# Attention: middle chunk of the values zero-padded to 128 rows, and the scaling of attention rows moved off VectorE

## The edit

The middle chunk of the values is kept twice (MID and MIDB), each with the other lane's 64 rows set to zero, so its matmuls contract over 128 rows as the others do; the values of a head come in six transfers instead of three. The turned-back sums go to another place in PSUM. For the eight normal units of a body ScalarE copies them to x unscaled (`take`), and GpSimd scales half a body at a time in x (`scale`); VectorE still scales the tail. The sum with 1e-9 and the reciprocal are done once per body on VectorE. TensorE's waits are changed to match.

```diff
-    OUT0 = 1536 + S // 2
+    OUT0 = OT0 + P
...
@@ sync: load(t)
-            sp.dma_start(vb[:, buf, 0:TPP, :], v_rows[t].rearrange("(c p) d -> p c d", p=P)).then_inc(v_in[buf], 16)
+            for lane, at_, first in ((0, 0, 0), (1, PAIRS + 1, DH)):
+                sp.dma_start(vb[:, buf, at_:at_ + PAIRS, :],
+                             v[t, lane, first:first + PAIRS * P].rearrange("(c p) d -> p c d", p=P)).then_inc(v_in[buf], 16)
+            sp.dma_start(vb[0:DH, buf, MID, :], v[t, 0, PAIRS * P:S]).then_inc(v_in[buf], 16)
+            sp.dma_start(vb[DH:P, buf, MIDB, :], v[t, 1, 0:DH]).then_inc(v_in[buf], 16)
...
@@ gpsimd
-        def row_sums(body, i):
-            g.wait_ge(masked, tiles_before(body, i) + LANES)
-            g.sem_inc(pool_passed, 1)
-            g.tensor_scalar(osum[:, i % 2, :], rsum[:, i % 2, :], 1e-9, None, ALU.add).then_inc(summed, 1)
+        def scale(n, h):
+            g.wait_ge(inverted, n + 1)
+            g.wait_ge(taken, NORMAL * n + PAIRS * (h + 1))
+            first = x_of(n * BODY + h * PAIRS)
+            rows = xf[:, first:first + TPP * XW].rearrange("p (t w) -> p t w", w=XW)
+            for lane in range(LANES):
+                t = rows[:, lane * (PAIRS + 1):lane * (PAIRS + 1) + PAIRS, 0:DH]
+                r = orec[:, n % 2, h * PAIRS:(h + 1) * PAIRS, lane].unsqueeze(2).to_broadcast([P, PAIRS, DH])
+                ins = g.tensor_tensor(t, t, r, ALU.mult)
+            ins.then_inc(scaled, 1)
...
@@ scalar
+        def take(body, i):
+            act.wait_ge(out_done, unit(body, i) + 1)
+            first = x_at(body, i)
+            dst = xf[:, first:first + (PAIRS + 2) * XW].rearrange("p (t w) -> p t w", w=XW)
+            act.activation(dst[:, 0:PAIRS + 2:PAIRS + 1, 0:DH],
+                           ps[:, OUT0:OUT0 + P].rearrange("p (t w) -> p t w", w=DH), ACT.Copy).then_inc(taken, 1)
...
                 copy_pt(b, i + 1, 1)
+                if not tail(i):
+                    take(b, i)
...
@@ tensor: scores, weighted
-            wait(pe, normed, unit(body, i) - 3)
...
+            wait(pe, taken, normal_before(u))
+            wait(pe, tail_normed, tails_before(u))
...
                         k = c + lane * (PAIRS + 1) if c < PAIRS else MID
-                        rows = slice(0, P) if c < PAIRS else to
-                        m = pe.matmul(ps[to, OT0:OT0 + P], vb[rows, st, k, :], pt[rows, i % 2, k * P:(k + 1) * P],
+                        w = k if c < PAIRS else (MID, MIDB)[lane]
+                        m = pe.matmul(ps[to, OT0:OT0 + P], vb[:, st, w, :], pt[:, i % 2, k * P:(k + 1) * P],
                                       start=c == 0, stop=c == PAIRS)
...
@@ vector
-        def invert(body, i):
-            dve.wait_ge(summed, unit(body, i) + 1)
-            dve.reciprocal(orec[:, i % NREC, :], osum[:, i % 2, :]).then_inc(norm_chain, 1)
...
-                ins = dve.tensor_tensor(dst[:, 0:PAIRS + 2:PAIRS + 1, 0:DH], o[:, :, :],
-                                        orec[:, i % NREC, :].unsqueeze(2).to_broadcast([P, LANES, DH]), ALU.mult)
...
+        def add_sums(n):
+            dve.wait_ge(masked, LANES * BODY * (n + 1))
+            dve.tensor_scalar(osum[:, :, :], rsum[:, n % 2, :, :], 1e-9, None, ALU.add).then_inc(summed, 1)
+        def invert(n):
+            dve.wait_ge(summed, n + 1)
+            wait(dve, scaled, HEADS * (n - 1))
+            dve.reciprocal(orec[:, n % 2, :, :], osum[:, :, :]).then_inc(inverted, 1)
+        def norm_tail(n):
+            ...
```

More of the change, by code:

```diff
@@ L38 @@
 NUNIT = NBODY * BODY
-NREC = 6
 W2 = LANES * S
@@ L43 @@
 ODD = TPP + PAIRS
-NVB = ODD + 1
+MIDB = ODD + 1
+NVB = MIDB + 1
+NORMAL = BODY - 1
+VLOADS = 6 * 16
 N = B * S
@@ L106, in build @@
     ident = sb("ident", [P, P])
-    tri = sb("tri", [P, P])
     ones = sb("ones", [P, P])
@@ L114, in build @@
     thr = sb("thr", [P, 2, LANES])
-    rsum = sb("rsum", [P, 2, LANES])
-    osum = sb("osum", [P, 2, LANES])
-    orec = sb("orec", [P, NREC, LANES])
+    rsum = sb("rsum", [P, 2, BODY, LANES])
+    osum = sb("osum", [P, BODY, LANES])
+    orec = sb("orec", [P, 2, BODY, LANES])
     mtau = sb("mtau", [P, 1])
@@ L158, in build @@
     q_t = [None] * 2
+    tri = nc.alloc_sbuf_tensor_at("tri", [P, P], F32, offset=WB)
     kh = [nc.alloc_sbuf_tensor_at(f"kh{a}", [P, S], F32R, offset=WB + HALF + a * S * 4) for a in range(2)]
@@ L311, in build @@
     out_done = sem("out_done")
+    v_zero = sem("v_zero")
     summed = sem("summed")
-    norm_chain = sem("norm_chain")
-    normed = sem("normed")
+    inverted = sem("inverted")
+    taken = sem("taken")
+    scaled = sem("scaled")
+    tail_normed = sem("tail_normed")
     emb_in = sem("emb_in")
@@ L409, in tiles_before, with normal_before, tails_before, sums @@
         return LANES * unit(it, i)
-    assert ITER % 2 == 0 and ITER % NREC == 0
+    def normal_before(u):
+        return u // BODY * NORMAL + u % BODY
+    def tails_before(u):
+        return u // BODY
+    def sums(u):
+        return rsum[:, u // BODY % 2, u % BODY, :]
+    assert ITER % 2 == 0
     def x_at(it, i):
@@ L418, in x_at, with x_of @@
         return it * (BUFS * DH) + pair * (TPP * XW - D) + (h * HEADS + head) * DH + row * XW
+    def x_of(u):
+        return x_at(u // ITER, u % ITER)
     q_rows = qT.rearrange("t l d q -> t (l d) q")
@@ L439, in build, with bodies_of @@
     GS0 = 3328
-    def chunk_ready(k):
-        return BODY * (H // HEADS + k + 1)
+    def bodies_of(k):
+        return min(NBODY, H // HEADS + k + 1)
     def low_after(c):
@@ L530, in _ @@
         for b in range(1, NBODY):
-            sp.wait_ge(normed, b * BODY)
+            sp.wait_ge(pv_done, b * BODY)
             if b + 1 < NBODY:
@@ L536, in _ @@
             t0 = (b - 1) // (H // HEADS)
+            sp.wait_ge(scaled, HEADS * b)
+            sp.wait_ge(tail_normed, b)
             sp.dma_start(x_rows[:, t0 * TPP:(t0 + 1) * TPP, c0 * P:(c0 + 1) * P],
@@ L626, in attention @@
                         cast_qk(t)
-                row_sums(b, i)
+                g.wait_ge(masked, tiles_before(b, i) + LANES)
+                g.sem_inc(pool_passed, 1)
+                n = unit(b, i) // BODY - 1
+                if n >= 0 and i % BODY in (1, 3):
+                    scale(n, i % BODY // 2)
                 for t in range(STEPS):
@@ L689, in _ @@
             load_quarter(1, 1, i)
+        for h in range(HEADS):
+            scale(NBODY - 1, h)
         g.wait_ge(transposed, 2 * NUNIT)
@@ L880, in route_copy @@
             if n // RG == KD - 1 and (n - 2) // RG < KD - 1:
-                act.wait_ge(normed, NUNIT)
+                act.wait_ge(scaled, HEADS * NBODY)
+                act.wait_ge(tail_normed, NBODY)
                 act.dma_start(x_rows[:, NT - TPP:NT, D - P:D], x[:, NT - TPP:NT, D - P:D]).then_inc(x_stored, 16)
@@ L1079, in weighted @@
             if i % BODY % PAIRS == 0 and not tail(i):
-                pe.wait_ge(v_in[st], body * 48 + 48)
+                pe.wait_ge(v_in[st], (body + 1) * VLOADS)
+            if u == 0:
+                pe.wait_ge(v_zero, 4)
             pe.wait_ge(pt_ready, 2 * u + 2)
+            wait(pe, taken, normal_before(u))
+            wait(pe, tail_normed, tails_before(u))
             if tail(i):
@@ L1089, in weighted @@
                             k = c + t * (PAIRS + 1) if c < PAIRS else MID
-                            w = (k if own else XTRA + c) if c < PAIRS else MID if own else ODD
-                            rows = slice(0, P) if c < PAIRS else to
+                            w = (k if own else XTRA + c) if c < PAIRS else (MID, MIDB)[t] if own else ODD
                             q0 = k * P + half * DH
-                            m = pe.matmul(ps[to, OT0 + half * DH:OT0 + half * DH + DH], vb[rows, st + t, w, :],
-                                          pt[rows, i % 2, q0:q0 + DH], start=c == 0, stop=c == PAIRS)
+                            m = pe.matmul(ps[to, OT0 + half * DH:OT0 + half * DH + DH], vb[:, st + t, w, :],
+                                          pt[:, i % 2, q0:q0 + DH], start=c == 0, stop=c == PAIRS)
             else:
@@ L1107, in t_part @@
             k = n // RG
-            pe.wait_ge(normed, min(NUNIT, chunk_ready(k)))
+            pe.wait_ge(scaled, HEADS * bodies_of(k))
+            pe.wait_ge(tail_normed, bodies_of(k))
             if n < 3:
@@ L1118, in t_part, with turn_back @@
             tr.then_inc(xr_t, 1)
-        def turn_back(body, i, last):
+        def turn_back(body, i):
             u = unit(body, i)
-            if last and i + 3 >= ITER:
-                pe.wait_ge(normed, u)
             pe.wait_ge(ot_ready, u + 1)
@@ L1134, in attention @@
                     t_part(i + 3 - ITER)
-                turn_back(b, i, last)
+                turn_back(b, i)
                 if not (last and i + 2 >= ITER):
@@ L1368, in _ @@
         dve.memset(two[:, :], 2.0)
+        dve.memset(vb[DH:P, :, MID, :], 0.0).then_inc(v_zero, 1)
```

(43 more changed lines are left out.)

## What the kernel has to compute

```python
def _attn_ref(q, k, v, tau):            # q, k, v: (4, 8, 576, 64)
    scores = np.matmul(q, k.transpose(0, 1, 3, 2)) / np.sqrt(64)
    thresh = np.max(scores, axis=-1, keepdims=True) - tau
    scores = np.where(scores >= thresh, scores, -1000000000.0)
    attn = np.exp(scores - np.max(scores, axis=-1, keepdims=True))
    attn = attn / (np.sum(attn, axis=-1, keepdims=True) + 1e-09)
    return np.matmul(attn, v)

def reference(...):
    x = attn_out.transpose(0, 2, 1, 3).reshape(2304, 512)
    x = _moe_ref(x, ...)     # top-1 of 8 experts: route by cosine, relu(x @ w1[e]) @ w2[e], gated
    return _moe2_ref(x, ...) # h = x @ w_in; (h * tanh(softplus(h))) @ w_out
```

## The kernel as it stood

| what | us |
|---|---|
| time, median of 3 executions (lowest to highest) | 1045.08 (1043.44 to 1045.23) |
| span of the profiled execution | 1044.0 |
| TensorE busy, whole span | 1016.4 (97%) |
| VectorE busy, whole span | 633.3 (61%) |
| from 100 to 140 us (attention): TensorE, VectorE, ScalarE, GpSimd busy | 39.95, 38.81, 30.55, 17.27 |
| from 60 to 260 us: TensorE's weight loads after an idle time with no releaser, ahead of the value matmuls (L1101) | 16.2 in 96 waits |
| granted TensorE clock, share of full, from 20 to 290 us | 1.00 |

### Profiler output for the unedited kernel

How to read it: one execution, slowest core, us unless ns; L and a number is a source line. 1 busy time by engine, 2 the same in 40 slices (tenths; PEclk the granted TensorE clock), 3 DMA queues, 4 the chain that set the end, 5 groups by cost and what they waited for, 6 DMA issues and landing times.

```text
span 1044.0 us, 21304 instructions
## 1 busy us (share of the span) xinstructions
PE 1016.4 (97%) x6926; PEld 858.2 (82%) x6926; DVE 633.3 (61%) x1556; ACT 502.8 (48%) x1020; POOL 558.0 (53%) x576
## 2 busy tenths in 40 slices
PE   9999999999949999999999999999999999999996
PEld 6777888787727888888888889999999999999995
DVE  7999999999763222222222227667666666666663
ACT  5777777777662222222222225455555545455542
POOL 2344343421437778985720727866556565565564
PEclk9999999999978999999999999999999999999998
DMA  9176544642436989996824646100100100000000
GB/s 252 44 210 193 164 127 137 170 123 84 154 112 189 285 281 361 346 338 220 276 85 182 184 144 196 42 31 31 31 1 31 31 20 29 11 30 0 11 21 30
DMA packets 101126, 135.95 MB, mean 130 GB/s; under 512 B 34800, under 2 KB 52464, under 8 KB 100528
## 3 DMA queue, kind: packets, MB, share of 16 engines
q1 hardware_dynamic: 72688, 66.54, 21.7%
q0 software_dynamic: 22336, 60.30, 18.3%
q10 hardware_dynamic: 6016, 7.96, 2.2%
HBM read 118.78 MB, written 16.00 MB: 129 GB/s over the span
## 4 chain that ended last, share of the span: by engine, by line
PE 76%; DVE 1%; ACT 1%; issue 1%; POOLq 0%; POOL 0%; DVEq 0%; ACTq 0%
PE ps L1215 22%; PE ps L1217 22%; PE ps L1216 22%; PE ps L1241 2%; PE ps L1101 2%; PE ps L1211 1%; PE ps L1053 1%; PE ps L1072 1%; PE ps L1290 1%; PE ps L1066 1%; PE ps L1117 1%; PE ps L1162 1%; ACT junk L898 1%; PE ps L1044 0%; PE ps L1126 0%
## 5 line engine op out<-in xcount | busy, mean ns | idle before, releaser
L656 POOL TENSOR_TENSOR wl<-stage,wh 128x512 fp32r<-128x512 f32 x128 | 162.0, 1295 | 29.5 <-DMA stage<-w 14.7
L775 POOL TENSOR_TENSOR mg<-mw,mr 128x384 f32<-128x384 f32 x96 | 117.3, 1222 | 73.6 <-DVE mr L1664 73.2
L833 ACT ACTIVATE ex<-sc,rmin 128x576 f32<-128x576 f32 x144 | 108.9, 776 | 68.3 <-DVE sc L1421 68.3
L781 POOL TENSOR_TENSOR gl<-mg,gh 128x384 fp32r<-128x384 f32 x96 | 98.6, 1027 | 79.2 <-ACT gh L977 78.2
L1215 PE MATMUL ps<-yth,winh 128*128 128x384 f32 x384 | 130.9, 341 | 0.0
L1217 PE MATMUL ps<-yth,winl 128*128 128x384 f32 x384 | 129.5, 337 | 0.0
L1216 PE MATMUL ps<-ytl,winh 128*128 128x384 f32 x384 | 128.8, 335 | 0.0
L1421 DVE TENSOR_SCALAR_CACHE_REDUCE sc<-ps,nscale 128x576 f32<-128x576 f32 x144 | 112.0, 815 | 7.3 <-PE ps L1053 3.3
L1441 DVE SCALAR_TENSOR_TENSOR pm<-sc,thr,ex 128x576 f32<-128x576 f32 x144 | 112.2, 816 | 2.7 <-issue 0.4
L1216 PE MATMUL ps<-woutl,gh 128*128 128x512 f32 x288 | 113.5, 394 | 0.0
L1215 PE MATMUL ps<-wouth,gh 128*128 128x512 f32 x288 | 113.0, 392 | 0.0
(11 more groups left out here) (207 smaller groups left out, 2405.3 us busy)
## 6 DMA issues: line engine op xcount, KB each, us to landing
stage<-w SPq DMA_DIRECT2D x128, 256.0 KB, 6.8
wh<-w POOLq DMA_DIRECT2D x32, 1024.0 KB, 8.2
y_dense<-yo ACTq DMA_DIRECT2D x25, 256.5 KB, 5.8
k_t<-kT SPq DMA_DIRECT2D x16, 288.0 KB, 4.2
vb<-v SPq DMA_DIRECT2D x16, 288.0 KB, 4.7
q_t<-qT SPq DMA_DIRECT2D x15, 288.0 KB, 3.6
stage<-w_in SPq DMA_DIRECT2D x16, 256.0 KB, 3.3
winh<-w_in POOLq DMA_DIRECT2D x1, 4096.0 KB, 13.6
```

The source lines that it names most:

```text
L656: g.tensor_tensor(dst, raw, src.bitcast(F32), ALU.subtract).then_inc(w_split, 1)
L775: g.tensor_tensor(mg[:, f % 2, :], mw[:, f % 2, :], mr[:, f % 2, :], ALU.mult).then_inc(g_done, 1)
L781: g.tensor_tensor(gl[:, f % 4, :], mg[:, f % 2, :], gh[:, f % 4, :].bitcast(F32), ALU.subtract).then_inc(gl_ready, 1)
L833: act.activation(ex[:, i % 2, t * S:(t + 1) * S], sc[:, i % 2, t * S:(t + 1) * S], ACT.Exp, bias=rmin[:, i % 2, t:t + 1], scale=-1.0).then ...
```

## A guess before measuring

TensorE was taken to set the pace in attention, with VectorE close behind. The terms 10 + 2.4 + 1.5 - 1 made 13 us less: 1032.5 us, 1026 to 1041 in 8 cases of 10, with a 0.87 chance of faster.

## Measured

About level: a run takes 0.26% more time than it did.

| kernel | median us | ratio to before, 95% interval |
|---|---|---|
| before (8 executions, 1043.34 to 1045.55) | 1044.49 | |
| changed (8 executions, 1046.94 to 1048.06) | 1047.40 | 1.0026 [1.0016, 1.0036] |

The change made the kernel slower by 2.9 us, where 13 us less was forecast. The spans of the profiled executions are 1044.0 us before and 1045.4 us after. The usual span of before is shorter: nine timed executions of it had spans of 1041.6 to 1043.5 us, median 1042.4, and the eight of the changed kernel 1045.1 to 1046.3. So the trace of before is an execution some 1.6 us longer than the middle one, and the two traces by themselves show less than the whole loss.

A forecast was written before the change was run, and what follows sets the result against it.

The forecast's parts named there:

- the later stages shift with it: Behind attention: the stages after it start earlier by the 13 us saved, with no change of their own counted.
- TensorE's saving per unit: Attention's value matmuls: 128-row loads in place of four 64-row loads save 0.16 us in each of 63 units, 10 us.
- For the tail 0.3 us was estimated: Attention's tails: two pairs of 64-row halves in 1.75 us; 0.3 us saved in eight tails makes 2.4 us.
- The tail on VectorE: Attention: TensorE's moments of waiting for masks or for the longer tail product go, an estimated 1.5 us.
- a wait of the value matmuls for ScalarE's copy: Slower case, chance 0.08 slower: the copy comes last; 0.1 us beyond the saving in each of 72 units gives 1052 us.
- VectorE's relief: Attention: VectorE loses the product into x and the 0.16 us reciprocal, together 0.37 us a unit, so TensorE stays the limit.
- The 1 us for more transfers of values: At the start: more transfers of values cost about 1 us, counted against the savings.

## Afterwards

### Why the forecast was wrong: right about TensorE's saving, wrong about VectorE's, and blind to an address

The prediction was 1032.5 us (1026 to 1041), faster; measured was 1047.4 us against 1044.5 us before, ratio 1.0026 [1.0016, 1.0036], slower.

**Main cause: x moved by 224 bytes.** The change took a 512-byte tile out from ahead of x and enlarged three others, so that the stationary operands that the experts and the dense block lay over x began at 32 bytes past a multiple of 64 instead of at a multiple of 64. The changed kernel with 224 unused bytes put back took 1039.3 us, 8.1 us less, and the kernel before with 32 unused bytes added ahead of x took 1052.5 us, 8.3 us more. Without the shift the change is faster, ratio 0.9952 [0.9935, 0.9969]. The step that failed is the last clause of the sum, "the later stages shift with it", which put their own time at unchanged: the first expert matmul did start 5.2 us earlier (310.19 instead of 315.40 us), but from there to the end the stages took 735.2 instead of 728.6 us, with TensorE never idle and at full granted clock from 350 to 600 and from 660 to 1000 us in both. With the address put back the same stretch took 727.4 us. Each matmul of 512 columns took 0.233 us instead of 0.229 us.

The address is not all of it: at the old addresses the change won 4.9 us, where 13 were forecast. The rest is in attention.

**TensorE's saving per unit: right in size, counted in too many units.** The prediction took 0.16 us in each of 63 units (there are 64 normal ones); the value matmuls of a unit went from 1.39 us to 1.24 us. In one unit of each body nothing was saved (3.60 us before, 3.62 after): behind it come the tail's scores, which use 64-row tiles too, so the idle time only moved from inside the value matmuls to behind them. For the tail 0.3 us was estimated; it went from 1.75 to about 1.32 us. Together 8 x (7 x 0.15 + 0.43) = 11.8 us were there to be had, where the prediction had 12.4. The gap that went is an idle time of 0.17 us of the weight loads where 64-row tiles follow 128-row tiles. The Trainium skill, page TensorEngine Tiling (Array Packing), section Key Properties, says that a change of tiling mode drains TensorE. By that rule the trace agrees: the 0.17 us is there with the 64-row chunk and gone without it. The padded chunk alone, all else as before, took 1036.5 us, 7.8 us less.

**The tail on VectorE: wrong in sign.** The prediction gave 1.5 us back for the tail's products and the waits for masks. Waits for masks did go (TensorE's second group of transposes waited for them 3.2 us in 13 times before and 0.5 us in 2 after), and more came in their place. In the changed kernel the next value matmuls wait for the tail's products, since the turned-back sums now lie in their PSUM bank: 1.3 us in each of seven bodies, 9.1 us in all. The move off VectorE without the padded chunk, at the old addresses, took 1050.6 us, 6.4 us more than before, with the same 9.1 us of wait. The prediction had named a wait of the value matmuls for ScalarE's copy as the way to a slower kernel; the wait came, but for VectorE's tail product, for which the diff adds a condition of its own (`wait(pe, tail_normed, ...)`) beside the one for the copy.

**VectorE's relief: mis-sized.** The prediction took 0.21 + 0.16 = 0.37 us off VectorE's round. The trace shows 0.08: from the last score tile to the first mask it was 0.51 us with the product and the reciprocal in between, and 0.43 us without. The thresholds follow 0.12 us behind the last score tile and the masks 0.31 us behind the thresholds' start; the two removed operations had lain in gaps of this kind. So VectorE's round is still 3.40 us beside TensorE's 3.49, and the tail products of 0.9 us cannot be absorbed. With the tail's wait moved from the value matmuls to the next scores the kernel took 1037.4 us, only 1.9 us less than 1039.3: the 9.1 us of wait were mostly standing over VectorE's own time. The padded chunk alone, with all of VectorE's work left to it, took 1036.5 us, so with this placing the move off VectorE won nothing; it helped only where it paid for its own wait (with the move the padding is worth 1050.6 - 1039.3 = 11.3 us, without it 7.8). That VectorE's time is what is left rests on the timelines of these runs; no run took VectorE's tail products away altogether. Putting the tail products behind the thresholds to fill the gap took 1041.1 us, 3.7 us more: in that trace a threshold operation was held up until a GpSimd operation ended.

**The start: no cost seen.** The 1 us for more transfers of values does not show: the first value matmuls started at 14.14 us, at 15.10 us before. In the traces of all kernels with six transfers they started at 14.0 to 14.7 us, and in the two with three transfers at 14.4 and 15.1 us.

The sum as measured, in one body of the two profiled executions: the tail's round grew by 0.93 us (0.43 saved, 1.29 waited, 0.07 unexplained), the two rounds behind it shrank by 0.70 us (0.30 from the padding, the rest from waits that went), the other six by 0.72 us; a body takes 0.49 us less, seven of them 3.4 us. From the first value matmuls to the last tail it is 263.8 us before and 260.1 us after; with the earlier start 5.2 us were in hand at the first expert matmul, and 6.6 us were lost behind it.

### What to carry to other kernels

A change of tile sizes moves whatever is allocated behind them; print the start addresses before and after, and keep the stationary operands of the long matmul stages where they were, or a gain in one stage can be paid back in another that the diff does not touch. An operation removed from an engine is worth what the distance between the starts of its neighbours shrinks by (here 0.08 us), not its own duration (here 0.37 us for two): where a neighbour depends on a result just made, the gap stays. A saving that sits between two kinds of tile has to be looked up in each unit, since what comes next decides whether the gap goes or only moves. When a buffer moves to another PSUM bank, follow the waits that move with it, in the rare unit (here the tail) as well as in the common one.

### What the runs showed of the hardware

- At the full granted clock, matmuls of 512 columns followed each other every 0.229 us (mean from 350 to 1000 us) with the stationary tiles at a multiple of 64 bytes and every 0.233 us at 32 bytes past one; over the kernel this is 8.1 and 8.3 us in two pairs of kernels. Matmuls of 384 columns whose streamed tile was shifted in the same way kept 0.177 us. The weight loads' own mean did not change (188 ns in both traces), so no row shows where in the engine the time goes; other offsets were not tried. At half the granted clock (1.2 instead of 2.4 GHz), in about the first twelve expert matmuls, the spacing is 0.43 us with both addresses.
- Weight loads of 64-row tiles behind loads of 128-row tiles began after 0.17 us of idle time in attention. Where another 64-row group followed anyway, taking the first one away saved nothing (3.60 and 3.62 us).
- VectorE's threshold operation on 128x2 elements took 0.23 us as a rule and up to 1.22 us when it came just behind the start of a GpSimd product, ending about 0.02 us after it. In the eight traces none that began during a GpSimd product ended before it. The Trainium skill, page SBUF — State Buffer, section Who interferes with whom, describes a port pair shared by VectorE and GpSimd as an exclusive lock, held for a whole instruction, which `tensor_scalar` can ask for. By that rule the trace agrees: the operation is blocked to the end of the other one, not merely slowed. The mask operations on 128x576 elements took 0.81 to 0.82 us, but hardly ever ran beside a GpSimd product in attention, as GpSimd's work waits for them; the one that did (at 215.08 us, with the tail products behind the thresholds; the product ran from 214.12 to 215.53 us) took 1.07 us.
